# The first three expert tiles placed between the last batch's feed-forward tile and the routing of its slot rows

### What does this kernel compute?

```python
# attention: xread = softmax(x @ state.T) @ state, sread = softmax(state @ x.T) @ x, rows = [xread, sread]
xn = x / sqrt(mean(x * x) + 1e-06) * rms_g          # 4352 x 512
x = (silu(xn @ w_gate) * (xn @ w_val)) @ w_out      # inner width 1536
do_compute = x @ w_skip > 0
e_idx = argmax(x @ w_router)                        # 8 experts
for e in range(8):
    h = maximum(x[mask_e] @ w1[e], 0)               # 512 x 1024
    y = prob_of_e * (h @ w2[e])                     # 1024 x 512
    out[mask_e] = x[mask_e] + y
```

### What does the change do?

- The leading expert is chosen from the counts after seven batches (in tile `t` = B-1), not eight; six units of its weights are fetched at the end of that tile, the last two during the slot tile. Their landing buffers are the router rows and other tiles that are free by then.
- Routing of the last batch is packed into slots 1, 3 and 5 of the slot tile. Even slots of that tile do nothing.
- In the slot tile the down projection follows four steps behind the up projection; the last four are done after the last up.
- Three tiles of the leading expert take rows of the eight batches. The padding of its region is written ahead of them and the slot rows are scattered after they are loaded. Their work is interleaved with the slot rows' transposes, logits and ranks. The tables are made after that; they count the leading expert's tiles from its fourth on. If it had fewer than three full tiles of rows by then, the partly filled ones are run again.
- The tables get eight more operations on VectorE and are 50 entries long instead of 43. The second expert's weights are still fetched once the tables are there.

```diff
-    TMAX = (NTOK - E) // P + E
-    TN = TMAX + 2
+    N_EARLY = 3
+    TMAX = (NTOK - E) // P + E + N_EARLY
+    LAG = 4
+    TN = N_EARLY + -(-(TMAX - N_EARLY) // STRIDE) * STRIDE + 2
...
-        ps_y, ps_ht = ps_o[0], (ps_o[1], ps_o[2])
+        ps_y, ps_ht = ps_o[2], (ps_o[3], ps_b)
...
+            front(B)
+            for f in range(1, FC):
+                if f > 1:
+                    up(B, 0, f)
+                    for s in slots_after_up(f):
+                        slot(B, s)
+                up(B, 1, f)
+                if f >= LAG:
+                    down(B, f - LAG)
...
-            rows_turned(B)
-            logits(B)
-            rank(B)
...
+            down(B, FC - LAG)
+            down(B, FC - LAG + 1)
             turn_rows(0)
+            down(B, FC - 2)
+            down(B, FC - 1)
             first_products(0)
             turn_rows(1)
+            rows_turned(B)
             turn_hidden(0)
+            logits(B)
+            first_products(1)
+            turn_rows(2)
+            rank(B)
+            second_products(0)
+            turn_hidden(1)
+            first_products(2)
+            second_products(1)
+            turn_rows(3)
+            turn_hidden(2)
             pe.wait_ge(m_tab, N_TAB)
...
+            act.wait_ge(g_done, f_at(B, FC - 1))
+            split_high(0, 0, units=(0, 1))
             rows_high(0)
+            split_high(0, 0, units=(2, 3))
+            rows_out(B)
+            act.wait_ge(v_done, f_at(B, FC - 1))
             split_high(0, 1)
             relu(0)
             rows_high(1)
             hidden_high(0)
+            route_exp(B)
+            relu(1)
+            rows_high(2)
+            hidden_high(1)
+            relu(2)
+            rows_high(3)
             act.wait_ge(m_tab, N_TAB)
+            load_xr(N_EARLY + 1)
+            hidden_high(2)
             with act.If(act.value_load(tab_n[0:1, 0:1], min_val=1, max_val=E) > 1):
                 for part in range(2):
                     split_high(1, part)
...
+                if t == B - 1 and s == SLOT_OF_NORM + 2:
+                    first_turn()
                 if t == B:
-                    if s == 0:
+                    if s == 1:
                         route_max(B - 1)
-                    elif s == 1:
                         route_pick(B - 1)
-                    elif s == 2:
                         route_mask(B - 1)
                     elif s == 3:
                         label(B - 1)
-                    elif s == 4:
                         rank_totals(B - 1)
                     elif s == 5:
                         rank_places(B - 1)
-                    elif s == 6:
                         first_regions()
-                    elif s == 7:
-                        first_turn()
...
+            split_low(0, 0, units=(0, 1))
             rows_low(0)
-            list_turns()
+            split_low(0, 0, units=(2, 3))
             split_low(0, 1)
             relu(0)
             rows_low(1)
+            turned_copies(B)
             hidden_low(0)
+            route_copies(B)
+            route_max(B)
+            route_pick(B)
+            route_mask(B)
+            relu(1)
+            rows_low(2)
+            label(B)
+            rank_totals(B)
+            last_regions()
+            rank_places(B)
+            finish(0)
+            hidden_low(1)
+            list_rows()
+            list_turns()
+            relu(2)
+            finish(1)
+            rows_low(3)
+            hidden_low(2)
...
+            pool.wait_ge(m_first, N_FIRST_TURN)
+            pool.wait_ge(m_pad_top, 16)
+            for t in range(N_EARLY):
+                load_early(t)
+            scatter_rows(B)
+            pool.wait_ge(m_pad, E * 16)
+            pool.wait_ge(m_tab, N_TAB)
+            load_xr(N_EARLY)
...
+                if t == B - 1:
+                    sp.wait_ge(m_first, N_FIRST_TURN)
+                    sp.wait_ge(logit_done, (B - 1) * CH * (1 + E))
+                    top_expert = sp.value_load(tab_x0[0:1, 0:1], min_val=0, max_val=E - 1)
+                    for u in range(6):
+                        load_unit(u, top_expert)
```

More of the change, by code:

```diff
@@ L54, in build @@
     NU, UW = 8, D * FE * 2 // P // 8
+    LAG = 4
+    assert REACH == N_EARLY * P
     FB = BANK // P
@@ L148, in build @@
         xres = sb(mlp, "xres", [P, RP])
-        pad = xres
+        pad = sb(mlp, "pad", [P, RP])
+        early_rows = [sb(mlp, f"early_rows{i}", [P, RP]) for i in range(N_EARLY - 1)] + [xres]
         tile_no = sb(mlp, "tile_no", [P, TN])
-        raw_sb = sb(mlp, "raw_sb", [P, 3, UW])
         cnt = sb(mlp, "cnt", [P, E])
@@ L176, in build @@
         yf = y[:, :, :].rearrange("p c k -> p (c k)")
[L177 to L180, removed]
+        raw = ([wrb[:, 2 * i:2 * i + 2, :].rearrange("p a m -> p (a m)") for i in range(4)]
+               + [w[:, :, :].rearrange("p a m -> p (a m)") for w in (product, xn[:, 2:4, :], xat)]
+               + [yf[:, CS * RP:CS * RP + UW]])
         hh = xn[:, 0:2, :].rearrange("p a m -> p (a m)")
-        ps_y, ps_ht = ps_o[0], (ps_o[1], ps_o[2])
+        ps_y, ps_ht = ps_o[2], (ps_o[3], ps_b)
         const_ld = sem("const_ld")
@@ L214, in build @@
         rt, rt_pe, rt_act, scatter = sem("rt"), sem("rt_pe"), sem("rt_act"), sem("scatter")
-        m_const, m_first, m_tab, m_pad = sem("m_const"), sem("m_first"), sem("m_tab"), sem("m_pad")
+        m_const, m_first, m_tab = sem("m_const"), sem("m_first"), sem("m_tab")
+        m_pad_top, m_pad = sem("m_pad_top"), sem("m_pad")
+        m_next = sem("m_next")
+        m_early = [sem(f"m_early{i}") for i in range(N_EARLY - 1)]
         m_raw = [sem(f"m_raw{i}") for i in range(NU)]
@@ L300, in staged, with rank_bank, h_part @@
             return y[:, i % NW, 0:BANK], w_ld[i % NW], (i // NW + 1) * 16
+        def rank_bank(t):
+            return ps_a if t < B else ps_o[0][:, S // 2:S]
+        def h_part(h, t, f):
+            if t < B:
+                return h[:, f % 2, 0:chunks_of(t) * P]
+            return h[:, f % LAG // 2, f % 2 * CS * P:(f % 2 + 1) * CS * P]
         def turn_bank(t, k):
@@ L392, in slot @@
                     rank(t - 1)
-                elif t == B and s == 2:
+                elif t == B and s == 1:
                     rank(B - 1)
@@ L439, in down @@
                 for c in range(chunks_of(t)):
-                    hhi, hlo = (a[:, f % 2, c * P:(c + 1) * P] for a in h_s)
+                    hhi, hlo = (h_part(a, t, f)[:, c * P:(c + 1) * P] for a in h_s)
                     pe.matmul(ps_o[c][:, :], hhi, whi, start=(f == 0), stop=False)
@@ L495, in pe_program @@
                 turn_in(0, k)
-            for t in range(T):
+            for t in range(B):
                 front(t)
@@ L527, in turn_rows @@
             def turn_rows(t):
-                pe.wait_ge(m_xa, t * 16 + 16)
-                if not (isinstance(t, int) and t == 0):
+                rows = xr
+                if isinstance(t, int) and t < N_EARLY - 1:
+                    rows = early_rows[t]
+                    pe.wait_ge(m_early[t], 16)
+                elif isinstance(t, int) and t == N_EARLY - 1:
+                    rows = xres
+                    pe.wait_ge(m_xb, 16)
+                elif isinstance(t, int):
+                    pe.wait_ge(m_next, 16)
+                else:
+                    pe.wait_ge(m_xa, (t - N_EARLY) * 16)
+                if isinstance(t, int) and t == 0:
+                    pe.wait_ge(rt, rt_at(B - 1, "place"))
+                else:
                     pe.wait_ge(m_xlo, t)
                 for k in range(KD):
-                    last = pe.transpose(ps_a[:, k * P:(k + 1) * P], xr[:, k * P:(k + 1) * P], ident[:, :])
+                    last = pe.transpose(ps_a[:, k * P:(k + 1) * P], rows[:, k * P:(k + 1) * P], ident[:, :])
                 last.then_inc(m_xt, 1)
@@ L539, in first_products @@
                 nth = turn_of(t)
-                pe.wait_ge(m_wlo, nth * NU + NU // 2)
+                first = isinstance(t, int) and t == 0
+                if not first:
+                    pe.wait_ge(m_wlo, nth * NU + NU // 2)
                 pe.wait_ge(m_xlo, t + 1)
@@ L547, in first_products @@
                     for k in range(KD):
+                        if first and half == 0:
+                            pe.wait_ge(m_wlo, k + 1)
                         blk = k * (FE // BANK) + half
@@ L734, in act_program @@
                     hidden(t, f)
-                    if f < FC - 1:
+                    if f < FC - 1 and t < B:
                         for s in slots_after_down(f):
@@ L742, in act_program @@
                         split_in(t + 1, k)
-                rows_out(t)
-            route_exp(B)
+                    rows_out(t)
             def load_xr(t):
[L749 to L752, removed]
+                row = act.value_load(tab_r[0:1, bass.ds(t, 1)], min_val=0, max_val=E * CAP - P)
                 act.dma_start(xr[:, 0:ROW], sorted_rows[bass.ds(row, P), :]).then_inc(m_xa, 16)
```

(114 more changed lines are left out.)

131 lines of the change are left out of this document (65 added, 66 removed).

### Where does the old version spend its time?

How to read it: one execution, slowest core, us unless ns; L and a number is a source line. 1 busy time by engine, 2 the same in 40 slices (tenths; PEclk the granted TensorE clock), 3 DMA queues, 4 the chain that set the end, 5 groups by cost and what they waited for, 6 DMA issues and landing times.

```text
span 1345.9 us, 19194 instructions
## 1 busy us (share of the span) xinstructions
PE 1287.4 (96%) x6016; PEld 1061.0 (79%) x6017; DVE 684.0 (51%) x1545; ACT 468.5 (35%) x776; POOL 87.5 (7%) x112
## 2 busy tenths in 40 slices
PE   4999999999999999999999999999984999999996
PEld 3778888888888888888888888888973888888885
DVE  4444466357537646744753764563436432552524
ACT  3554333343324333334342433213224321432322
POOL 1000000100100010010001001001101011111011
PEclk8999999999999999999999999999996999999998
DMA  5453612431431152152225112322378521543521
GB/s 160 147 188 129 214 48 58 121 94 48 132 115 57 50 169 84 48 162 80 60 87 158 50 61 86 109 73 63 113 260 290 181 64 61 181 142 111 184 70 28
DMA packets 75104, 152.64 MB, mean 113 GB/s; under 512 B 19647, under 2 KB 27839, under 8 KB 74912
## 3 DMA queue, kind: packets, MB, share of 16 engines
q1 hardware_dynamic: 64736, 127.74, 29.7%
q0 software_dynamic: 6560, 17.23, 3.9%
q10 hardware_dynamic: 3744, 6.84, 1.8%
HBM read 118.82 MB, written 37.28 MB: 116 GB/s over the span
## 4 chain that ended last, share of the span: by engine, by line
PE 86%; DMA 5%; SPq 3%; DVE 2%; issue 2%; ACT 1%; ACTq 1%; DVEq 0%; POOL 0%; POOLq 0%
PE ps_v L420 7%; PE ps_g L420 7%; PE ps_v L422 7%; PE ps_v L421 7%; PE ps_g L422 7%; PE ps_g L421 6%; PE ps_o L443 6%; PE ps_o L442 6%; PE ps_o L441 6%; PE ps_o L572 3%; PE ps_o L574 3%; PE ps_o L573 3%; PE ps_a L349 2%; PE ps_a L370 2%; PE ps_g L550 1%
## 5 line engine op out<-in xcount | busy, mean ns | idle before, releaser
L937 DVE TENSOR_TENSOR hraw<-ps_g,hraw 128x512 f32<-128x512 f32 (+1 forms) x108 | 71.4, 661 | 209.4 <-ACT hraw L680 209.4
L420 PE MATMUL ps_g<-weights_sb 128*128 128x512 f32 (+1 forms) x432 | 173.3, 401 | 2.0 <-DVE hraw L937 2.0
L420 PE MATMUL ps_v<-weights_sb 128*128 128x512 f32 (+1 forms) x432 | 171.9, 398 | 1.2 <-DVE hraw L943 1.2
L422 PE MATMUL ps_g<-weights_sb 128*128 128x512 f32 (+1 forms) x432 | 164.6, 381 | 0.0
L421 PE MATMUL ps_g<-weights_sb 128*128 128x512 f32 (+1 forms) x432 | 164.1, 380 | 0.0
L422 PE MATMUL ps_v<-weights_sb 128*128 128x512 f32 (+1 forms) x432 | 164.0, 380 | 0.0
L421 PE MATMUL ps_v<-weights_sb 128*128 128x512 f32 (+1 forms) x432 | 163.4, 378 | 0.0
L687 ACT ACTIVATE h_hi<-hraw 128x512 fp32r<-128x512 f32 (+1 forms) x108 | 65.7, 608 | 277.6 <-DVE hraw L943 277.6
L441 PE MATMUL ps_o<-weights_sb,h_hi 128*128 128x512 f32 x408 | 160.3, 393 | 0.1
L960 DVE SCALAR_TENSOR_TENSOR product<-y,wrb 128x512 f32<-128x512 f32 x252 | 160.3, 685 | 0.0
L443 PE MATMUL ps_o<-weights_sb,h_lo 128*128 128x512 f32 x408 | 159.2, 390 | 0.0
(11 more groups left out here) (229 smaller groups left out, 1997.4 us busy)
## 6 DMA issues: line engine op xcount, KB each, us to landing
weights_sb<-wo_split SPq DMA_DIRECT2D x96, 512.0 KB, 3.6
raw_sb<-in_w SPq DMA_DIRECT2D x18, 512.0 KB, 4.7
xt_in<-in_x_cols SPq DMA_DIRECT2D x16, 512.0 KB, 3.9
xa<-in_x_rows SPq DMA_DIRECT2D x16, 512.0 KB, 4.7
out<-y SPq DMA_DIRECT2D x8, 1024.0 KB, 6.1
xr<-sorted_rows ACTq DMA_DIRECT2D x26, 257.0 KB, 2.8
sorted_rows<-xres SPq DMA_DIRECT2D x8, 771.0 KB, 8.0
xres<-sorted_rows POOLq DMA_DIRECT2D x24, 257.0 KB, 3.0
```

The source lines that it names most:

```text
L420: pe.matmul(ps[:, 0:w], whi, xhi, start=(k == 0), stop=False)
L422: last = pe.matmul(ps[:, 0:w], wlo, xhi, start=False, stop=(k == KD - 1))
L937: dve.tensor_tensor(hraw[:, 0:w], ps_g[:, 0:w], hraw[:, 0:w], ALU.mult).then_inc(gmul, 1)
```

### How fast was the old version?

| what | before |
| --- | --- |
| time, median of 3 (range) | 1345.71 us (1344.41 to 1347.03) |
| the profiled execution, time / span | 1347.83 us / 1345.9 us |
| TensorE matmul (PE) busy | 1287.4 us, 96% |
| VectorE (DVE) busy | 684.0 us, 51% |
| ScalarE (ACT) busy | 468.5 us, 35% |
| DMA, mean rate | 113 GB/s |
| mean granted TensorE clock | 0.98 |

### What happened to the run time?

Faster: a run takes 0.69% less time than it did.

| | before | after |
| --- | --- | --- |
| time, median (range), 6 runs each | 1345.33 us (1343.85 to 1349.05) | 1337.03 us (1333.26 to 1339.36) |
| ratio, 95% interval | | 0.9931 (0.9908 to 0.9955) |
| the profiled execution, time / span | 1347.83 / 1345.9 us | 1333.69 / 1331.7 us |
| PE busy, mean granted clock | 1287.4 us, 0.98 | 1284.2 us, 0.986 |

The kernel is faster by 0.7% (0.45 to 0.92%), 9.3 us by the ratio.

The account below looks back on a forecast made before the run. TensorE was taken to bound the kernel except in the passage the change fills. 22 us won less 6 us (packed routing, lower clock) gave 16 us, so 1330 us, between 1322 and 1341 us.

Parts of the forecast that it names:

- the prediction's bound: Between the slot rows' transposes and the second expert tile's first products, 27 us can be won at most.
- The order of events: After the slot tile: first products near 1002 us, tables begun near 1026.5 us, loop started near 1043 us.
- the 1 us of wait expected at the slot rows' logits: After the first early tile's first products, the slot logits wait about 1 us for VectorE.
- The slot tile: Packed routing in its first steps, where no down projection covers VectorE, costs TensorE 3 to 4 us of idleness.
- The step that failed: The second expert's 4 MB, issued at 1037 us, need 14 us; the third tile's second products just cover them.
- 22 us won: The loop starts near 1043 us with two tiles (25.5 us) more done than before at 1039.54 us.
- the lower clock: After the packed routing's wait and the later one, TensorE's lower clock costs 2 to 3 us.
- The rival: Second expert's weights late: 12 us wait before fourth tile's relu, 7 us at slot tile and tables, 1349 us; slower 0.07.

Follow-up runs that it names:

- the second trace of the changed kernel: The changed kernel run again with no edit: 1339.74 us, ratio 0.9945 to the kernel before.

### Why was the prediction right, and where it was off?

**The main cause.** The kernel before left TensorE idle while the slot rows' counts, the padding, the scatter and the loads of the first tile followed one another: 22 us of idle time between 1000 and 1040 us, the rest partly at the lower clock. The change puts three tiles there whose rows do not need the slot rows, with weights that have landed by then. TensorE's busy time in those 40 us rose from 18.0 to 36.0 us and its granted clock from 0.66 to 0.98, and from the end of the slot tile to the fifth expert tile's turned hidden rows the time fell from 87.2 to 70.8 us, by 16.4 us. With the weights fetched only at the slot tile's end, as before, and all else changed, the kernel took 1342.5 us, a gain of 0.26% in place of 0.55 to 0.7%: the early tiles alone keep a part of the gain, and the fetch ahead of time brings the rest. From the start of the slot tile to the fifth tile's turned hidden rows that is 145.4 us before, 137.2 us with the early tiles and the late fetch, and 131.0 and 132.3 us in the two traces of the full change. The fetch ahead without the early tiles was not run. In the trace of the kernel before, four of the eight units were split by 1017.8 us, and the first tile's rows, for which TensorE waited 14.7 us, came only at 1022.5 us, after the counts and the scatter. So the weights did not end that wait; that an early fetch by itself would have gained little is argued from this and not tested. The lag of the down projection does not carry the gain: with two steps in place of four the kernel took 1338.1 us, ratio 0.9940.

**The order of events: right.** The 16.4 us won in the passage stay under the prediction's bound: that no more than 27 us of the 38 us passage could be won. The prediction followed the new order with the durations of before. It had the first products start at 1002 us (1002.4), the tables begin at 1026.5 us (1026.9) and end as TensorE runs dry (1037.3 us, with TensorE dry from about 1036.4 us), and the loop start at 1043 us (1045.2). The two vector engines kept up in the early tiles but for 0.4 us, at the first tile's hidden rows; the 1 us of wait expected at the slot rows' logits did not come.

**The slot tile: right in kind, somewhat too high.** 3 to 4 us of new idleness were forecast for the packed routing; the tile grew by 2.1 us. The rank of the last batch now waits 2.35 us for VectorE against 0.35 us before, and 0.5 us is added two steps on.

**The step that failed: the prediction had the third tile's second products just cover the fetch of the second expert's weights.** They did not. It put the fetch at 14 us from 1037 us on. The first unit was issued at 1039.1 us, 1.8 us after the last table, and the last one landed at 1056.0 us, 16.9 us later. The size of the fetch by itself was about right: with the leading expert's weights fetched at the slot tile's end, little else ran beside their eight units, and the last of those landed 13.5 us after the first issue. The second expert's units shared the DMA engines with two loads of rows, with the scatter of the first tiles' output and, from 1048.3 us on, with the first units of the third expert; how much each of them cost was not tested. The split followed, and the fourth tile's relu ended at 1059.2 us, while TensorE had been ready since 1058.3 us and had been held up by 0.3, 0.6 and 0.9 us around it. That pass, from the fourth tile's first products to the fifth's, took 16.0 us, 3.8 us over the usual 12.3 us, where the forecast had no cost. Moving the split behind the relu, and nothing else, cut the time from the first tile's turned rows to the fifth tile's turned hidden rows by 3.0 us and brought the kernel to 1334.2 us. Asking for the fourth tile's rows 2 us earlier cut that wait from 5.2 to 3.2 us, and nothing of it arrived at the fifth tile, which started 5.2 us after the split of the last weight unit began, with the rows early or late: a wait that is long in the list, and not the one that binds.

**A term left out: the way out of the loop.** Before the last tile's second products TensorE idled 4.5 us, against 2.25 us before, though its operands were ready 2.9 us ahead of the start (0.7 us before). Waits of TensorE, at the end of the kernel after and of the kernel before:

```profile
PE ps_o L610 <- issue: 4.5, 1, 4.5
```

```profile
PE ps_o L572 <- DVE h_lo L1198: 2.2, 1, 2.2
```

The loops run to a fixed count in passes of five tiles and skip what is not there. With the tiles counted from 0, the last one is tile 23. Starting at tile 3, it is the first of its pass and four are skipped, then four whole passes; starting at tile 1, two were skipped and three passes. These numbers come from the code and from the 24 tiles of rows that both traces show; that the skipping is what the 2.2 us are was not tested.

**The sum.** Forecast: 22 us won, 6 us lost (the packed routing and the lower clock), 16 us. In the profiled execution 20.2 us were won from the end of the slot tile to the fourth tile's first products, the lower clock counted in, and 2.1 us lost in the slot tile: 18.1 us against 16 forecast. Then the weights took 3.8 us and the loop's end 2.2 us, which leaves 12.1 us. The 1.8 us by which the slot tile began earlier bring 13.9 us, but they are no gain of the change: in the second trace of the changed kernel it began when it did before, at 943.5 us. The median gain is smaller still, 8 to 9 us, and the execution of the kernel before that was profiled lay 2.5 us over its median. The measured median lies inside the range partly by luck: the two costs left out (6.0 us) were in part made up by a passage 2 us better than forecast, and the range was wide enough for the rest. The executions of the changed kernel lie between 1333.3 and 1339.4 us in one set and between 1336.2 and 1342.1 us in another. A second trace of it, 3.3 us longer, has 1.8 us of the difference ahead of the slot tile, in tiles that the change does not touch (two waits for VectorE near 65 and 71 us come to 4.4 us there and to 3.4 us in the first trace), and 1.0 us in the slot tile. What makes an execution short or long in that place was not settled.

**The rival** (weights so late that the whole gain goes, 1349 us) was right on where the trouble would be, and off on its size by a factor of three: not 12 us but 3.8 us.

### What carries over to other kernels?

Work that fills a gap has to be followed to the next thing that depends on the filled time: here the tables, and with them the next expert's weights, moved behind the filler, and the gap came back, smaller, one tile later. Ask of every wait in the list whether something else ends later: a wait cut by 2 us moved nothing behind it, a change of order that left the long wait alone took 3 us out. And when a burst of weights is moved, look at the small loads that will run beside it, since they become the next wait.

### What did the runs show of the hardware?

A small load beside a burst is slow. The 257 KB of a tile's rows take a median of 2.8 us, and over 9 us when issued from ScalarE in the middle of the second expert's 4 MB, issued from SyncE, with the DMA share at 1.00 from 1045 to 1050 us (in the run with the fourth tile's rows earlier and the split moved). By the Trainium skill, DMA: Bandwidth & Descriptors, section "Issuing engines are not separate DMA queues", transfers started by different engines run on the same 16 DMA engines and interleave; by that rule, the trace agrees.

All the traffic together ran faster during that burst than the 301 GB/s of the gap before, on which the forecast of 14 us rested. In a window of the kernel after, with the DMA share and GB/s at the line's end:

```profile
1050.00:1055.00 5.00, 4.08 (x19) 2.94 (x18) 3.82 (x4) 3.09 (x4) 0.00 (x0) 1.00 1.05 407
```

The Trainium skill, same page, section "Specifications", gives about 358 GB/s as one core's half of what HBM gives its two cores and 435 GB/s as the fabric's ceiling; this traffic, with one core at work, stands above the first and under the second, and the measurement decides. The weights were late for all that: SyncE's eight issues took from 1039.1 to 1044.8 us, and the last unit landed 11.6 us after its own. Their 4 MB in the 16.9 us from the first issue to the last landing are 248 GB/s; the rest of the traffic was not theirs.

The clock after a wait varies between executions. After 5.2 to 5.7 us of idleness TensorE was at 1.2 GHz (granted clock 0.50) in both traces of the changed kernel. In one the fourth tile's first products took 5.8 us, nearly all at full clock, in the other 8.2 us, half of them at 1.2 GHz: TensorE resumed work at 1042.1 and 1044.5 us, and its matmuls were back at full speed at about 1045.6 and 1053.4 us. The Trainium skill, TensorE: Matmul & The Clock Gate, Part 1, says that the moment of the change moves by about half a microsecond from run to run. It moves here as well, but by more than 5 us, and the measurement decides.
